# Gate products with 64 moving columns, and five extra matmuls behind the first rows' transposes

## What was changed

The layer-2 gate now stands in the middle of a buffer of zeros. The eight chunks of an expert's `w2` no longer write eight separate results of 8 columns: each chunk's matmul streams 64 columns, a window of that buffer in which the gate lies at the chunk's own place and zeros lie elsewhere, and all twelve matmuls of an expert add into one accumulated result of 64 columns. The buffers lie in `y_lo`, which the expert tiles write later. VectorE sets four more stretches of zeros at the start. And behind the transposes of the very first tile's rows, `keep_clock` is called a second time with five matmuls.

```diff
-        gate_w = [sb("gate_w1", [P, GW]), sb("gate_w2", [P, E])]
-        gate_w_b = [sb("gate_w1_b", [P, 2, GW]), sb("gate_w2_b", [P, 2, E])]
+        WIDE = FC * E
+        y_lo = sb("y_lo", [P, SUB, DE])
+        gate_w2_wide, gate_w2_b_wide = y_lo[:, 0, 0:2 * WIDE - E], y_lo[:, 1, 0:2 * WIDE - 2 * E]
+        gate_w = [sb("gate_w1", [P, GW]), gate_w2_wide[:, WIDE - E:WIDE]]
+        gate_w_b = [sb("gate_w1_b", [P, 2, GW]), gate_w2_b_wide[:, WIDE - 2 * E:WIDE].rearrange("p (a e) -> p a e", a=2)]
...
-        N_CONST = 12
-        WARM = 14
+        N_CONST = 16
+        WARM, WARM_UP = 14, 5
...
+            for wide_w, n in ((gate_w2_wide, E), (gate_w2_b_wide, 2 * E)):
+                nc.vector.memset(wide_w[:, 0:WIDE - n], 0.0).then_inc(consts_made, 1)
+                nc.vector.memset(wide_w[:, WIDE:2 * WIDE - n], 0.0).then_inc(consts_made, 1)
...
                 for i in range(FC // 2):
-                    nc.tensor.matmul(ps_gates[e][:, 2 * i:2 * i + 2, :], b[:, i * P:(i + 1) * P], gate_w_b[1][:, :, :], start=True, stop=False)
+                    pair_at = WIDE - 2 * E - 2 * i * E
+                    nc.tensor.matmul(ps_gates[e], b[:, i * P:(i + 1) * P], gate_w2_b_wide[:, pair_at:pair_at + WIDE], start=(i == 0), stop=False)
                     for f in (2 * i, 2 * i + 1):
-                        last = nc.tensor.matmul(ps_gates[e][:, f, :], (a0, a1)[f // 4][:, f % 4 * P:(f % 4 + 1) * P], gate_w[1][:, :],
-                                                start=False, stop=(f % 2 == 1))
+                        at = WIDE - E - f * E
+                        last = nc.tensor.matmul(ps_gates[e], (a0, a1)[f // 4][:, f % 4 * P:(f % 4 + 1) * P], gate_w2_wide[:, at:at + WIDE],
+                                                start=False, stop=(f == FC - 1))
...
-            def keep_clock():
+            def keep_clock(n):
-                for i in range(WARM):
+                for i in range(n):
                     nc.tensor.matmul(ps_h[:, i % 2, :], w1a_hi[0][:, 0:P], w1a_hi[0][:, 0:512], start=True, stop=True)
...
                     transpose_buffer(0, 0)
+                    keep_clock(WARM_UP)
...
-            keep_clock()
+            keep_clock(WARM)
```

More of the change, by code:

```diff
@@ L153, in build @@
         h_lo = sb("h_lo", [P, FC, T], F32R)
-        y_lo = sb("y_lo", [P, SUB, DE])
         y = sb("y", [P, SUB, DE])
```

## The program it belongs to

```python
w = softmax(weight_gen)                       # (2, 3584, 8, 7)
x = einsum('bshk,bskhg->bshg', w, windows_of(x))   # 7168 tokens x 192

# layer 1: two experts a token
logits = x @ w_gate + log1p(exp(x @ w_noise)) * noise
for e in top2(logits):                        # 8 experts, F = 1024
    out += softmax_of_top2 * (relu(x @ w1[e]) @ w2[e])

# layer 2: one expert a token
logits = out @ w_gate2
e = argmax(logits)
final = softmax(logits)[e] * (relu(out @ w1_2[e]) @ w2_2[e])
```

## Baseline

| what | value |
|---|---|
| time, median of 3 runs | 1124.84 us (1115.07 to 1125.4) |
| time of the profiled execution | 1111.96 us |
| span in its profile | 1110.2 us |
| mean granted TensorE clock | 0.978 of full speed |
| TensorE busy | 1047.7 us (94%) |
| VectorE busy | 792.0 us (71%) |
| ScalarE busy | 562.0 us (51%) |
| GpSimd busy | 479.4 us (43%) |
| TensorE on the chain that ended last | 75% of the span |

### One profiled run, no edit

The page is one execution under the profiler, slowest core; times in us unless marked ns, Lnnn a source line. Parts: engine busy times, 40 slices in busy tenths (PEclk is TensorE's granted clock), DMA queues, the critical chain, the costliest instruction groups (busy, mean ns, idle before and its releaser), DMA issues.

```text
span 1110.2 us, 30041 instructions
## 1 busy us (share of the span) xinstructions
PE 1047.7 (94%) x7694; PEld 977.1 (88%) x7695; DVE 792.0 (71%) x1433; ACT 562.0 (51%) x1199; POOL 479.4 (43%) x515
## 2 busy tenths in 40 slices
PE   3999899999999999999999999999889889999996
PEld 3779699898999899999999989999779879999996
DVE  8998999999488755456666776555678966555663
ACT  2335245555544445445665444444775546555652
POOL 1000355656444345444544444445444535444551
PEclk9998899999999999999999999999999899999999
DMA  8439342333323243345564333334895735443420
GB/s 263 129 98 266 83 134 84 113 100 113 105 77 99 83 114 88 103 137 155 170 187 144 99 91 94 109 92 136 278 258 150 187 91 149 134 128 109 111 77 17
DMA packets 103578, 143.02 MB, mean 129 GB/s; under 512 B 27245, under 2 KB 81853, under 8 KB 103276
## 3 DMA queue, kind: packets, MB, share of 16 engines
q1 hardware_dynamic: 84700, 99.74, 30.9%
q0 software_dynamic: 18832, 42.74, 13.1%
HBM read 110.74 MB, written 34.40 MB: 131 GB/s over the span
## 4 chain that ended last, share of the span: by engine, by line
PE 75%; DVE 10%; issue 6%; DMA 4%; ACT 2%; DVEq 2%; ACTq 0%; POOL 0%; SPq 0%; POOLq 0%
PE ps_y L2067 19%; PE ps_y L2073 10%; PE ps_h L2004 8%; PE ps_h L2008 6%; PE ps_h L2005 6%; PE ps_h L2011 6%; PE ps_h L1992 4%; PE ps_h L1824 3%; PE ps_y L2094 2%; PE ps_x L1981 2%; PE ps_x L1982 2%; DVE h_lo L1165 2%; DMA row<-in_moe_w_dram 1%; DMA out_dram<-y,write_now 1%; PE ps_y L2100 1%
## 5 line engine op out<-in xcount | busy, mean ns | idle before, releaser
L2067 PE MATMUL ps_y<-w_hl,h_hi 128*128 128x400 f32 (+1 forms) x1296 | 357.6, 360 | 1.4 <-ACT h_hi L1634 1.1
L1165 DVE SCALAR_TENSOR_TENSOR h_lo<-ps_h,h_hi 128x512 fp32r<-128x512 f32 x392 | 250.6, 685 | 141.6 <-ACT h_hi L1634 136.3
L1634 ACT ACTIVATE h_hi<-ps_h 128x512 fp32r<-128x512 f32 x358 | 196.1, 595 | 212.2 <-PE ps_h L1992 138.5
L2073 PE MATMUL ps_y<-w_hl,h_lo 128*128 128x200 f32 (+1 forms) x1296 | 284.3, 260 | 2.0 <-DVE h_lo L1165 2.0
L2067 PEld LDWEIGHTS ps_y<-w_hl,h_hi 128*128 128x128 f32 x1296 | 236.0, 188 | 2.0 <-ACT h_hi L1634 1.5
L2073 PEld LDWEIGHTS ps_y<-w_hl,h_lo 128*128 128x128 f32 x1296 | 227.6, 191 | 4.2 <-DVE h_lo L1165 4.1
L623 POOL DMA_INDIRECT row<-x_rows,read_now x126 | 141.9, 1126 | 186.1 <-issue 159.5
L2004 PE MATMUL ps_h<-xa_hi,w1a_hi 128*128 128x256 f32 x648 | 197.2, 304 | 5.4 <-issue 3.7
L2008 PE MATMUL ps_h<-xa_lo,w1a_hi 128*128 128x256 f32 x648 | 185.0, 285 | 0.7 <-DVE xa_lo L1144 0.6
L2005 PE MATMUL ps_h<-xa_hi,w1a_lo 128*128 128x256 f32 x648 | 183.8, 284 | 0.0
L2011 PE MATMUL ps_h<-xb_hh,w1b_hl 128*128 128x256 f32 x648 | 182.7, 282 | 0.0
(11 more groups left out here) (266 smaller groups left out, 1674.6 us busy)
## 6 DMA issues: line engine op xcount, KB each, us to landing
w_raw<-in_moe_w_dram SPq DMA_DIRECT2D x32, 768.0 KB, 5.1
w1a_raw<-in_moe_w_dram SPq DMA_DIRECT2D x32, 512.0 KB
w1b_raw<-in_moe_w_dram SPq DMA_DIRECT2D x64, 256.0 KB
x_pad<-in_x_dram SPq DMA_DIRECT2D x2, 2688.0 KB, 10.5
x_rows<-tok SPq DMA_DIRECT2D x7, 512.0 KB, 3.3
x_rows<-tok SPq DMA_DIRECT2D x14, 256.0 KB
scaled_rows<-tok SPq DMA_DIRECT2D x14, 256.0 KB
scaled_rows<-tok SPq DMA_DIRECT2D x4, 896.0 KB, 7.8
```

Source lines behind the costliest of these rows:

```text
L1165: nc.vector.scalar_tensor_tensor(out=h_lo[:, i * GF:(i + 1) * GF, :], in0=ps_h[:, i, :].rearrange("p (f t) -> p f t", f=GF), scalar=0.0, i ...
L1634: act.activation(h_hi[:, i * GF:(i + 1) * GF, :], ps_h[:, i, :].rearrange("p (f t) -> p f t", f=GF), ACT.Relu).then_inc(h_hi_ready, 1)
L2067: nc.tensor.matmul(first, h_hi[:, i, cols], both_w, start=(i == 0), stop=False)
L2073: last = nc.tensor.matmul(second, h_lo[:, i, cols], high_w, start=False, stop=(i == FC - 1))
```

## Forecast, written ahead of the run

TensorE was taken to bound the stretch where the change acts, though not all of it. A 2.7 us clock gain less 0.2 us for the added work made 2.5 us faster; forecast 1120 us, range 1110 to 1126 us.

## On the chip

Run time stayed within half a per cent, down by 0.45%.

The changed kernel took 1113.07 us (median of 20 runs, 1109.41 to 1117.55); the kernel before took 1115.36 us beside it (median of 20 runs, 1111.93 to 1125.4). The ratio is 0.9955 with a 95% interval of 0.9937 to 0.9973. Of a mean of 1117.2 us before that is 5.0 us, between 3.0 and 7.0. The difference of the two medians is smaller (2.3 us) and that of the two means is 4.2 us: the kernel before has a share of long times, which its median leaves out. The spread shrank as well: 6 of the 20 times before were above 1119 us, none of the 20 after.

What follows compares the result with a forecast made beforehand.

Steps and rivals of the forecast that it cites:

- A pass of 64 columns takes no longer than one of 8: Gate products: 64 columns need about 0.06 us, under a narrow pass's 0.11 us; each expert keeps about 2.7 us.
- The clock stays up in the convolution's blocks behind the products of experts 1 and 2: Blocks of 4.48 and 4.52 us return to 2.83 us at full clock: TensorE gains 3.3 us, 2.7 us on the path.
- The 0.6 us held back for VectorE: In those two stretches VectorE, idle 0.7 and 1.1 us, would bound next, so 2.7 of 3.3 us were counted.
- No other fall lies on the path: Clock taken as 1.00 outside the two stretches, except a third fall at 105 us, which brings nothing.
- the fall at 105 us: A third clock fall, under VectorE's list work, claimed to bring nothing.
- The five matmuls cost 0.2 us: Behind the first transposes: 1.1 us at full clock against 0.74 us idle, overrunning by about 0.3 us, partly hidden.
- The four memsets: Four short memsets on VectorE at the start, while it waits for constants and taps: about zero.
- The strongest way to slower: Clock falls at another place, five matmuls at half clock: 1.9 us against a 0.74 us gap costs 1.1 us, giving 1126 us.

## Afterwards

### Why the prediction was right about the place and half as large as it should be

The forecast was a gain of 2.5 us (0.2%) and a time of 1120 us, with a chance of 0.85 for a change of less than 1%. The change is 0.45%, 5.0 us with an interval of 3.0 to 7.0 us: the direction was right, the gain was twice the forecast, and the 2.5 us lie outside its interval. When the changed kernel was measured again, 12 times, the gain was 0.54%. The 1113.07 us lie in the range given, 1110 to 1126 us, but the range was wide and that says little. Its point of 1120 us rested on a median of three runs, 1124.84 us, which 20 runs put at 1115.36 us. Against that, 1120 us would have been 4.6 us slower, not faster.

The main cause of the gain is TensorE's granted clock during and behind the gate products. With 8 and 16 moving columns a pass, TensorE is busy all the time and its clock still falls from 2.4 to 1.2 GHz, in some executions at one place and in some at another; with 64 columns it does so less often. In eight profiles 7 of 8 blocks behind narrow products of experts 1 and 2 had a fall, and 2 of 8 behind wide ones; during the last experts' products it was 4 of 4 and 0 of 4. With all products wide and no added matmuls the mean clock went from 0.974 to 0.981 and the time to 0.9962 of before (0.9943 to 0.9981); with the same accumulated result but narrow columns the clock stayed at 0.974 and the ratio was 0.9999 (0.9968 to 1.0030). So the columns do it, and not the single accumulation. What in the chip makes more columns hold the clock, these runs do not show.

The Trainium skill, "TensorE: Matmul & The Clock Gate", Part 1, says that a monitor sets the clock by how busy the engine has been recently, that there are two states, and that its window is "free-running" and does not reset when the kernel starts. The two states and the wandering from one execution to the next agree with these runs. That being busy keeps the clock does not, if busy is what the profile counts: TensorE was busy for 4.00 of 4.00 us in a stretch at clock 0.50.

Step by step:

- *A pass of 64 columns takes no longer than one of 8.* Right: four passes took 0.61 us, where four narrow ones had taken 0.63 us, and an expert's product took 2.71 us with either.
- *The clock stays up in the convolution's blocks behind the products of experts 1 and 2, which gives TensorE 3.3 us, of which 2.7 us reach the path because VectorE would bound next.* Right as a mechanism, too certain as a statement. In the profile of the changed kernel both blocks took 2.80 us instead of 4.48 and 4.52 us; in the second profile of the same kernel one took 2.80 and one 4.15 us. The 0.6 us held back for VectorE were not lost: between two fixed points of the convolution 33.00 us became 29.63 us, 3.4 us less, with VectorE busy all the time in both blocks. Where one block had the fall and the other not, it was 31.3 us, so each fall costs 1.7 us of the path. Over 12 runs with these two products alone wide the gain was 2.2 us (mean 1114.8 us against 1117.1 us), near the 2.7 us, but for another reason: the falls became rarer, not absent.
- *No other fall lies on the path.* This is the step that failed, and it was a term left out of the sum. It was read from one profiled execution, in which the clock was 1.00 in the whole stretch of five experts' products behind the convolution and fell only at 105 us, under VectorE's work. That execution took 1111.96 us, near the lowest of its kernel, and had no costly fall but the two. With narrow products in that stretch another execution ran it at half clock from about 90 to 100 us, which cost 5.4 us on the path; a third had the fall behind expert 0's products and lost about 1.7 us by it. Making the products of all experts but 1 and 2 wide brought a mean of 2.0 us (ratio 0.9974, 0.9950 to 0.9999). The times above 1119 us, about four in ten before, were gone in those 12 runs, as they were in the 12 with experts 1 and 2 alone wide. Of the fall at 105 us the prediction was right that it brings nothing: VectorE's marking of rows starts 28.0 us behind the convolution's last block with it and without it.
- *The five matmuls cost 0.2 us, as they overrun the idle time behind the first transposes by 0.3 us.* The overrun was right, the cost was not there. They took 1.24 us, and the tile's next matmul came 1.65 us behind the first transposes instead of 1.39 us. Its third matmul, which waits for another operand, came at 1.93 us in both, and from these transposes to the next tile's it is 8.36 us with them and 8.37 us without. In one execution without them the clock fell in that idle time and the tile took 9.71 us. That happened in one of five profiles without them and in none of three with them, so that they prevent this loss is likely and not shown. What they bring on average is open: 1.8 us between two means of 12 runs with all products wide, but a ratio of 0.9986 (0.9959 to 1.0012) with the five matmuls alone, and the one such fall that a profile shows cost 1.34 us, less than that difference.
- *The four memsets (zeros written by VectorE at the start) cost nothing.* Right: they lie in 0.42 us in which VectorE waited for constants; its next operation starts at 4.17 us in both profiles.
- *The strongest way to slower, a fall at another place with the five matmuls at half clock, 1126 us.* It did not come. Falls at other places did occur, but in the three profiles with the five matmuls the clock was 1.00 while those ran.

The profiled executions by themselves would have misled: the changed kernel's was 1.6 us longer than that of before. Its front was 2.42 us shorter, and 4.9 us were lost some 640 us later, where the second layer's weights and rows arrive together, in a part whose length differs by up to 5.1 us among the eight profiles.

### What to carry to other kernels

Where a pass of few columns takes as long as one of more, zeros that fill the pass are free, and here they kept the clock at 2.4 GHz more often, in the products and in the work behind: four passes of 64 columns took 0.61 us, like four of 8, and the mean clock rose from 0.974 to 0.981. Only 64 columns were tried. Before a clock fall is priced from a profile, ask in which other stretches of the same kind it could have stood in another execution; the scatter of the times (1111 to 1125 us here) hints that such executions exist, and the clock of each run says whether the clock is behind it: of 35 runs of the kernel before, those above 1119 us had a mean clock of 0.970 and those below 1115 us one of 0.978. For effects of a few microseconds take the mean granted clock and the times of many runs beside each other, and use the profile for the mechanism alone.

### What was not expected of the hardware

- TensorE fell to half clock while it was busy without a gap: 4.00 of 4.00 us busy at a granted clock of 0.50, with passes of 8 and 16 columns between transposes of 128. In another execution the same kind of stretch stayed at 1.00 for 17 us.
- A fall's price depends on who waits, not on its length alone: 1.7 us for each fall over one convolution block, 5.4 us for one over some 10 us of products, and nothing for one of about 17 us (105 to 122 us before). Among the products stands a short matmul that counts rows, and VectorE's chain waits for it. The fall of 5.4 us lay ahead of that matmul and stretched the wait from 2.22 to 7.66 us; the one at 105 us began after it was done, at 101.8 us.
- Five matmuls of 512 columns, 1.24 us of work, went into an idle time of 0.74 us without moving the end of the tile. They moved the next matmul by 0.26 us, and a wait two matmuls later took that up.
